# Second GEMM of a fused attention and two-MLP kernel: two passes of three row tiles instead of three passes of two, with a deeper ring of split inputs

### Which function is being tuned?

```python
def reference(**kw):
    attn = _attn_ref(q, k, v, cap)            # 2 batches, 12 heads, 448 tokens, head size 64, soft-capped softmax
    x = attn.transpose(0, 2, 1, 3).reshape(896, 768)
    h = x @ moe_w_in                          # 768 -> 2048   (first GEMM)
    g = np.maximum(0.01 * h, h)
    y = g @ moe_w_out                         # 2048 -> 768   (second GEMM)
    rms = np.sqrt(np.mean(y * y, axis=-1, keepdims=True) + 1e-06)
    yn = y / rms * rms_g
    gate, val = yn @ w_gate, yn @ w_val       # 768 -> 1536 each (third GEMM)
    return (gate / (1 + np.exp(-gate)) * val) @ w_out2   # fourth GEMM
```

### Which lines change?

The 768 rows of y are now made in two passes of three row tiles: rows 0, 1, 3 (six PSUM banks), then rows 2, 4, 5. A step is 18 matmuls, and there are 32 steps; g is split twice instead of three times. The last four steps of a pass run row by row, so that the first row tile is complete 48 matmuls before the pass's end and the second 24 before it. The ring of splits holds four steps; two of the four lie in tiles of `x_hi` and `x_lo` that the first GEMM has finished with. All weight tiles of the second GEMM are 384 columns wide instead of 256. At the entry of the third GEMM only P1 and P5 of the first unit come first; then P7, P6, P3 and P2 over column tiles 0 and 1, then over column tile 2, then the sum of squares (14 small matmuls instead of seven, since the last row's squares are multiplied apart and not added first), P4, and the next unit's P1. In VectorE's order `take_p5` of the second unit moves from before the square root into the second unit's place, behind the wait for the spread 1/rms. T2 is made from B22 and T1 in one operation instead of two. Beside this, in attention, `s_part` is one pair earlier and the last pair's reciprocal stands ahead of the normalising of the pair before it; and the early halves of the fourth GEMM's weights are lowered in two halves by GpSimd one unit later.

```diff
-    PASSES = KD // 2
-    STEPS = PASSES * N1
+    ROWS = [[0, 1, KH], [2, KH + 1, KH + 2]]
+    ROW_ORDER = ROWS[0] + ROWS[1]
+    ROW_BANK = {m: 2 * i for m, i in zip(ROW_ORDER, (0, 1, 2, 3, 0, 1))}
+    STEPS = 2 * N1
+    LATE = 4
...
+        def ring(i, b, beside, x):
+            return beside[:, cols(2 * (i % 4) + b)] if i % 4 < 2 else x[:, xs(((T2, T3), (B22, B21))[i % 4 - 2][b], KH - 1)]
...
                 if i < N1:
                     act.wait_ge(g_done, 4 * (f // 2 + 1))
-                if i > 1:
-                    act.wait_ge(prod_done, count[W_OUT + i - 2])
+                if i > 3:
+                    act.wait_ge(prod_done, count[W_OUT + i - 4])
+                elif i > 1:
+                    act.wait_ge(prod_done, W_OUT)
...
+            y_hi(B11, 2)
+            y_hi(T1, 2)
+            squares(2)
             y_hi(B22, 1)
             y_hi(B21, 1)
-            weight_hi(widx(U1 + 1, P5))
+            weight_hi(widx(U1, P6))
             y_hi(T2, 1)
             y_hi(T3, 1)
+            weight_hi(widx(U1, P3))
+            y_hi(T4, 1)
+            weight_hi(widx(U1, P2))
+            squares(KH + 1)
+            weight_hi(widx(U1, P4))
...
+            reciprocal(PAIRS - 1)
             normalise(PAIRS - 2)
             take_p5(0)
             combine(PAIRS - 2)
-            reciprocal(PAIRS - 1)
             normalise(PAIRS - 1)
...
-            second_half(KD - 2)
-            s_part(U1 + 1, P5)
-            second_half(KD - 1)
+            first_half(2)
+            y_lower(T1, 2)
+            second_half(KH + 1)
             t2_t3(1)
+            t4(1)
+            for blk in (T2, T3, T4):
+                y_lower(blk, 1)
+            second_half(KH + 2)
+            t2_t3(2)
+            t4(2)
             take_p5(U1)
...
-            take_p5(U1 + 1)
+            for blk in (T2, T3, T4):
+                y_lower(blk, 2)
+            s_parts(U1 + 1)
...
-            dve.wait_ge(r_bc_done, 2)
             for s in range(U1, UNITS):
                 if U1 < s < UNITS - 1:
                     s_parts(s + 1)
-                if s > U1 + 1:
+                if s > U1:
                     take_p5(s)
                 take_p7(s)
+                if s == U1:
+                    mean_square()
...
                 value_22(s)
+                if s == U1:
+                    inverse_root()
+                    dve.wait_ge(r_bc_done, 2)
...
+            for k in range(3):
+                for i in range(STEPS - LATE, STEPS):
+                    out_row(i, k)
 
             s = U1
-            pe.wait_ge(sq_done, 2 * (KD - 2))
-            pe.wait_ge(scaled_done, 2 * (KD - 2))
+            pe.wait_ge(sq_done, 8)
             product(s, P1)
             product(s, P5)
...
+            first, last_c = range(KH - 1), range(KH - 1, KH)
+            for j in (P7, P6, P3, P2):
+                product(s, j, first)
+            for j in (P7, P6, P3, P2):
+                product(s, j, last_c)
+            pe.wait_ge(acc_done, 2 * (KD - 1))
+            pe.wait_ge(sq_done, 2 * KD)
+            for t in range(TT):
+                pe.matmul(ps[:, 1, t:t + 1], sq_acc[:, t * 128:(t + 1) * 128], ones[:, 0:1], start=True, stop=False)
+                last = pe.matmul(ps[:, 1, t:t + 1], g[:, 22 * S + t * 128:22 * S + (t + 1) * 128], ones[:, 0:1],
+                                 start=False, stop=True)
+            last.then_inc(ss_done, 1)
+            product(s, P4)
             product(s + 1, P1)
-            pe.wait_ge(sq_done, 2 * KD - 1)
-            pe.wait_ge(scaled_done, 2 * KD)
+            pe.wait_ge(rinv_done, 1)
...
+            last.then_inc(rinv_spread, 1)
             product(s + 1, P5)
```

More of the change, by code:

```diff
@@ L483, in x_lo_parts, with add_squares @@
                                        ALU.subtract).then_inc(x_lo_done, 1)
[L485 to L489, removed]
+            def add_squares(m):
+                k = ROW_ORDER.index(m)
+                for b in range(B):
+                    pool.wait_ge(sq_done, 2 * k + b + 1)
+                    at_least(pool, acc_done, 2 * k + b - 1)
+                    pool.tensor_tensor(sq_acc[:, cols(b)], sq_acc[:, cols(b)], square_tile(m, b), ALU.add).then_inc(acc_done, 1)
             def y_lo(blk, c):
@@ L504, in _ @@
             x_lo_parts(PAIRS - 1)
-            for n in range(widx(1, 5), W_OUT + 5):
+            for n in range(widx(1, 5), W_OUT + 7):
                 weight_lo(n)
             pool.wait_ge(squares_zeroed, 1)
[L509 to L533, removed]
+            for i in range(4, STEPS):
+                weight_lo(W_OUT + i + 3)
+                if i == N1 - 1:
+                    add_squares(0)
+                    y_lo(B11, 0)
+                if i == N1 + 1:
+                    add_squares(1)
+                if i == N1 + 2:
+                    y_lo(B11, 1)
+                if i == N1 + 4:
+                    add_squares(KH)
+                if i == N1 + 5:
+                    y_lo(B22, 0)
+                    y_lo(B21, 0)
+            y_lo(B11, 2)
+            add_squares(2)
+            weight_lo(widx(U1, P6))
+            y_lo(B22, 1)
+            y_lo(B21, 1)
+            weight_lo(widx(U1, P3))
+            weight_lo(widx(U1, P2))
+            y_lo(B22, 2)
+            y_lo(B21, 2)
+            weight_lo(widx(U1, P4))
+            add_squares(KH + 1)
             def value_lo(k):
@@ L646, in _ @@
                     weight_hi(widx(s + 1, 6))
[L648 to L663, removed]
+            weight_hi(W_OUT + 5)
@@ new lines, in _ @@
+            weight_hi(W_OUT + 6)
+            g_hi(2)
+            g_hi(3)
+            for i in range(4, STEPS):
+                g_hi(i)
+                weight_hi(W_OUT + i + 3)
+                if i == N1 - 1:
+                    squares(0)
+                    y_hi(B11, 0)
+                    y_hi(T1, 0)
+                if i == N1:
+                    squares(1)
+                if i == N1 + 1:
+                    y_hi(B11, 1)
+                    y_hi(T1, 1)
+                if i == N1 + 3:
+                    squares(KH)
+                if i == N1 + 4:
+                    y_hi(B22, 0)
+                    y_hi(B21, 0)
+                if i == N1 + 5:
@@ L664, in _ @@
                     y_hi(T2, 0)
[L665 removed]
                     y_hi(T3, 0)
[L667 removed]
+                if i == N1 + 7:
                     y_hi(T4, 0)
[L669 to L674, removed]
+            y_hi(B11, 2)
+            y_hi(T1, 2)
+            squares(2)
             y_hi(B22, 1)
@@ L686, in _ @@
             y_hi(T4, 2)
+            squares(KH + 2)
+            for j in (P1, P5, P7, P6, P3):
+                weight_hi(widx(U1 + 1, j))
             act.wait_ge(ms_done, 1)
             act.activation(rms[:, 8:8 + TT], rms[:, 0:TT], ACT.Sqrt).then_inc(root_done, 1)
+            keep_p1(U1 + 1)
             act.wait_ge(rinv_spread, 1)
@@ L720, in _ @@
                     keep_p1(s)
-                for j in range(2 if s == U1 else 0, 5):
+                for j in range(0 if s > U1 else 5, 5):
                     weight_hi(widx(s + 1, j))
@@ L1273, in _ @@
-            for i in range(STEPS):
-                unit_out(i)
+                n, m = W_OUT + i, ROWS[q][k]
+                if k == 0:
+                    pe.wait_ge(w_lo_done, n + 1)
+                    pe.wait_ge(g_lo_done, 2 * i + 2)
+                w_c = slice(n % 7 * HALF + k * 128, n % 7 * HALF + (k + 1) * 128)
+                for w, x, beside, in_x in ((w_hi, "hi", ring_hi, x_hi), (w_hi, "lo", ring_lo, x_lo), (w_lo, "hi", ring_hi, x_hi)):
+                    for b in range(B):
+                        last = pe.matmul(ps[:, ROW_BANK[m] + b, 0:S], w[:, w_c], ring(i, b, beside, in_x),
+                                         start=(f == 0 and w is w_hi and x == "hi"), stop=(f == N1 - 1 and w is w_lo))
@@ new lines, in out_row @@
+                if k == 2:
+                    last.then_inc(prod_done, 1)
+                elif f == N1 - 1:
+                    last.then_inc(row_done, 1)
+            for taken in (c11_kept, u2_done, c22_done, c12_done, c21_done):
+                pe.wait_ge(taken, U1 - 1)
+            for i in (0, 1):
+                out_row(i, 0)
+                out_row(i, 1)
+            for taken in (c11_kept, u2_done, c22_done):
+                pe.wait_ge(taken, U1)
+            for i in (0, 1):
+                out_row(i, 2)
@@ new lines, in _ @@
+            for i in range(2, N1 - LATE):
+                for k in range(3):
+                    out_row(i, k)
+            for k in range(3):
+                for i in range(N1 - LATE, N1):
+                    out_row(i, k)
+            pe.wait_ge(c12_done, U1)
+            pe.wait_ge(c21_done, U1)
+            out_row(N1, 0)
+            pe.wait_ge(sq_done, 2)
+            out_row(N1, 1)
+            pe.wait_ge(sq_done, 4)
+            out_row(N1, 2)
+            for i in range(N1 + 1, STEPS - LATE):
+                for k in range(3):
+                    out_row(i, k)
```

(13 more changed lines are left out.)

243 lines of the change are left out of this document (97 added, 146 removed).

### What does the profiler show before the change?

One profiled execution on the slowest core, in us unless ns is written; L12 is line 12 of the kernel. 1 busy time (PEld: TensorE's weight loads), 2 busy tenths in 40 slices (PEclk: granted clock), 3 DMA queues, 4 the chain that ended last, 5 costly groups with the idle time before them and its releaser, 6 DMA issues.

```text
span 627.0 us, 7880 instructions
## 1 busy us (share of the span) xinstructions
PE 581.9 (93%) x2805; PEld 498.5 (80%) x2805; DVE 423.0 (67%) x550; ACT 278.3 (44%) x474; POOL 288.7 (46%) x254
## 2 busy tenths in 40 slices
PE   4996999979999999989988969899988889999998
PEld 3554555668899999977977758799978789999997
DVE  3258697668988774576488698988878887821110
ACT  5785787014333345565565445344434335421110
POOL 1006344356755533365456485756767765300000
PEclk9999899998999999999998979999989999999999
DMA  5266442121311221111121010411211112210001
GB/s 155 75 139 149 104 107 65 31 66 51 100 52 51 67 68 50 52 50 51 50 68 52 0 52 31 157 66 50 101 34 67 51 51 71 81 51 26 25 26 51
DMA packets 31014, 41.49 MB, mean 66 GB/s; under 512 B 17152, under 2 KB 18944, under 8 KB 30976
## 3 DMA queue, kind: packets, MB, share of 16 engines
q1 hardware_dynamic: 30976, 40.99, 22.3%
HBM read 38.15 MB, written 2.80 MB: 65 GB/s over the span
## 4 chain that ended last, share of the span: by engine, by line
PE 72%; DVE 16%; issue 5%; DMA 3%; ACT 3%; POOL 0%; SPq 0%; DVEq 0%; ACTq 0%
PE ps L1217 31%; PE ps L1269 14%; PE ps L1314 14%; PE ps L1168 7%; DVE ring_lo L939 4%; PE ps L1149 3%; PE ps L1172 2%; DVE s_sum L826 2%; DVE x_lo L1006 1%; PE ps L1153 1%; DVE s_sum L832 1%; DMA sums<-x_raw 1%; DVE a_t L848 1%; ACT probs L555 1%; DMA qk_raw<-in_qk 1%
## 5 line engine op out<-in xcount | busy, mean ns | idle before, releaser
L471 POOL TENSOR_TENSOR w_lo<-w_raw,w_hi 128x384 fp32r<-128x384 f32 (+1 forms) x108 | 115.6, 1073 | 141.6 <-ACT w_hi L578 141.0
L1217 PE MATMUL ps<-x_hi,w_hi 128*128 128x448 f32 x420 | 157.7, 376 | 19.4 <-DVE a_t L848 9.4
L1217 PE MATMUL ps<-x_hi,w_lo 128*128 128x448 f32 x420 | 156.1, 372 | 0.0
L1217 PE MATMUL ps<-x_lo,w_hi 128*128 128x448 f32 x420 | 156.0, 372 | 0.0
L471 POOL TENSOR_TENSOR w_lo<-s_sum,w_hi 128x384 fp32r<-128x384 f32 x80 | 90.7, 1145 | 59.1 <-ACT w_hi L578 59.0
L1217 PEld LDWEIGHTS ps<-x_hi,w_hi 128*128 128x128 f32 x420 | 80.4, 192 | 32.0 <-issue 23.2
L939 DVE TENSOR_TENSOR ring_lo<-g,ring_hi 128x448 fp32r<-128x448 f32 x96 | 67.8, 750 | 42.6 <-ACT ring_hi L598 41.5
L578 ACT ACTIVATE w_hi<-s_sum 128x384 fp32r<-128x384 f32 x80 | 41.6, 525 | 106.5 <-PE ps L1217 72.9
L1217 PEld LDWEIGHTS ps<-x_hi,w_lo 128*128 128x128 f32 x420 | 80.6, 192 | 6.8
L1217 PEld LDWEIGHTS ps<-x_lo,w_hi 128*128 128x128 f32 x420 | 80.6, 192 | 6.5
L598 ACT ACTIVATE ring_hi<-g 128x448 fp32r<-128x448 f32 x96 | 50.0, 570 | 48.4 <-PE ps L1269 48.4
(11 more groups left out here) (128 smaller groups left out, 847.7 us busy)
## 6 DMA issues: line engine op xcount, KB each, us to landing
w_raw<-in_w_in SPq DMA_DIRECT2D x16, 384.0 KB, 3.6
w_raw<-in_w_out SPq DMA_DIRECT2D x24, 256.0 KB, 2.6
qk_raw<-in_qk SPq DMA_DIRECT2D x12, 480.0 KB, 4.4
w_raw<-in_w_gate SPq DMA_DIRECT2D x12, 384.0 KB, 3.0
w_raw<-in_w_val SPq DMA_DIRECT2D x12, 384.0 KB, 3.6
w_raw<-in_w_out SPq DMA_DIRECT2D x8, 384.0 KB, 3.2
v_ones<-in_v SPq DMA_DIRECT2D x12, 224.0 KB, 3.6
recip_row<-recips SPq DMA_DIRECT2D x12, 224.0 KB, 4.4
```

Source lines behind the costliest of these rows:

```text
L471: pool.tensor_tensor(w_lo[:, c], source, w_hi[:, c].bitcast(F32), ALU.subtract).then_inc(w_lo_done, 1)
L1217: last = pe.matmul(ps[:, base(s) + BANK_OF[j], 0:S], w[:, w_c], x[:, xs(j, c)], start=(j in (P1, P5, P7, P6) and c == 0 and w is w_hi and ...
```

### How fast was the old version?

| what | value |
|---|---|
| median of three runs | 632.0 us (627.4 to 632.62) |
| profiled execution: its time, its span | 628.74 us, 627.0 us |
| TensorE matmul busy | 581.9 us, 93% |
| VectorE busy | 423.0 us, 67% |
| ScalarE busy | 278.3 us, 44% |
| GpSimd busy | 288.7 us, 46% |
| granted TensorE clock, mean | 0.98 of full speed |
| second GEMM's matmuls (L1269), start of the first and of the last | 227.6 and 357.8 us, 576 matmuls |

### What was expected?

The prediction took TensorE to bound the kernel, its matmuls following each other every 0.205 us. Its sum was 632 - 11 (second GEMM) - 2 (third GEMM's entry) - 1 (attention and fourth GEMM's halves) = 618 us, range 610 to 627.

### What happened to the run time?

The kernel now needs 4.0% less time.

The kernel after takes 604.99 us (median of four runs, 600.75 to 609.18) beside 630.79 us before (four runs, 627.4 to 632.62): a ratio of 0.9597, with a 95% interval of 0.9513 to 0.968, or 25 us less. Run again on another occasion it took 604.0 us beside 629.54, ratio 0.9575 (0.9502 to 0.9648). The forecast was 618 us with 610 to 627 as the range: the direction was right, the gain nearly twice as large as said.

What follows compares the result with a forecast made beforehand.

Steps and rivals of the forecast that it cites:

- the largest term: Second GEMM: 11 of about 12 us lost expected back.
- Second GEMM, 11 of 12 lost us to come back: Second GEMM: 576 matmuls need 118 us but run from 227.6 to 358.0; 11 of about 12 us lost return.
- the ring: Second GEMM: gives a split three steps of 3.7 us to be made, against one of 2.5 us.
- no new wait arises between the passes: Second GEMM: first four splits and the second pass's banks come free before they are needed.
- Fourth GEMM's weights in halves, "1 us" with attention: Fourth GEMM's halves: 1 us gained together with attention's reordering.
- Attention's order, the other part of that 1 us: Attention: reordering gains 1 us together with the fourth GEMM's halves.
- a possible loss of 4 us, at `take_p5`: First GEMM, in the strongest slower case (635 us): the earlier reciprocal holds P5's take by 4 us.
- Entry of the third GEMM, net 2 us of gain: Third GEMM's entry: most of some 7 us lost is covered, less added small matmuls and a new wait; net 2 us.
- The forecast's mechanism: Third GEMM's second unit: P5's take stands behind spread 1/rms and first unit's gates, so P3 waits 3 to 4 us.
- rows finished early: Third GEMM's entry: they cover most of some 7 us lost to a 3.7 us wait and a clock of 0.62.
- The sum of squares, 1.9 us more: Third GEMM's entry: 14 small matmuls more in two parts cost another 1.9 us.
- no wait for GpSimd ahead of it: Third GEMM's entry, in the strongest slower case (635 us): the sum of squares waits 3 us for GpSimd.

Runs made afterwards that it cites:

- the variant with 161.2 us for the stage: Kernel after with second unit's `take_p5` and third unit's sums ahead of the 1/rms wait, first unit's `take_p5` ahead of T4's last part: 598.78 us, ratio 0.9507.

### Why was the prediction too small?

The prediction said 14 us of gain, and some 25 were measured. The direction and the largest term were right. The failure is the smallest term: attention's reordering and the fourth GEMM's weight halves were put at 1 us together, without reading a wait from the profile for either. They are worth about 13 us, as much as the second GEMM. The main causes of the measured outcome are thus two: a second GEMM in which TensorE no longer waits (12.6 us, forecast), and four waits in the third GEMM that went when GpSimd's long operation was halved and its halves set apart (8.9 us, put at next to nothing).

- **Second GEMM, 11 of 12 lost us to come back: right.** It takes 117.8 us instead of 130.4, 12.6 us less, without a single wait. The reason given was only in part the right one. The prediction credited the ring, which gives a split three steps of time, and the smaller number of splits. With three-row passes, all steps done whole and splits held to two steps ahead, the stage took 124.6 us, so the wider pass brought 5.8 us; a ring of four added to that brought nothing (124.5 us), though in the three-pass kernel the ring alone brought 7.3 us (123.1 us). The rest, 6.6 us, came with the last four steps of a pass run row by row. The ring's worth here is that it makes this possible, since the splits of four steps must then stand at once. Without the row-by-row end TensorE stood 4.0 us at the turn of the passes, because the engines that split g had the first row's work ahead of it in their program order. The claim that no new wait arises between the passes is true only thanks to this.
- **Fourth GEMM's weights in halves, "1 us" with attention: the step that failed, measured at 8.9 us.** With this edit alone the kernel before took 620.27 us, ratio 0.9859 (0.9821 to 0.9897), and its third GEMM 169.8 us instead of 177.7. The cause is GpSimd holding VectorE: a lowering of 2.2 us over a whole tile stretched VectorE's first sum of weights from 0.55 to 2.19 us, the following sums took 1.2 to 1.4 us in turns with GpSimd, and `take_p5`, which must read P5's bank before P3 adds to it and stands behind them, kept TensorE waiting 1.8 to 1.9 us before P3 in each of four units. Halving the operation alone, or moving it alone between the weight tiles, left 0.9 to 1.1 us of each wait (623.7 and 624.26 us); the unit's delay did nothing (630.39 us). The page before already had the trail: 9.4 us of waits for `a_t`. The prediction read its waits from 215 to 400 us, a stretch that holds none of them. Part of the 8.9 us is the clock, and that part varies: in the profile before it fell behind one of the four waits, and in a variant with the same waits a unit later behind three.
- **Attention's order, the other part of that 1 us: 4 to 5 us.** Alone in the kernel before it gave 626.2 us, ratio 0.9921 (0.9891 to 0.9951); taken back in the kernel after it cost 4.2 us (608.16 against 604.0). A wait of 3.5 us in the first GEMM is gone with it; the last pair's sums go through memory, and their reciprocal now starts 6.6 us earlier. That the reciprocal did it, and not the sums of weights that the same edit moved, is read from the trace and was not tried apart. The prediction had the move only as a possible loss of 4 us, at `take_p5`; a new wait of 1.9 us for that operation stood in one profile of the kernel after and was 0.3 us in the other.
- **Entry of the third GEMM, net 2 us of gain: no gain to be seen.** The third GEMM takes 172.9 and 170.4 us against 169.8 us in the kernel before with the weight halves alone, so the new entry brings nothing or costs up to 3 us, and the third GEMM's length varies by as much with the clock alone. The forecast's mechanism is there: `take_p5` of the second unit, moved behind the spread 1/rms and the first unit's gates, makes TensorE stand 5.5 us before P3 where 3 to 4 were said, in a stretch with a clock of 0.72. Also, rows finished early do their part: with steps whole the stage took 177.6 us. What was missed is the four sums of weights between, which took 1.2 to 1.35 us each with GpSimd at work and not 0.55. With `take_p5` and these sums moved ahead, the stage took 164.2 us and the kernel 599.5 us. So the new entry is better than the old one once VectorE's order follows it.
- **The sum of squares, 1.9 us more: measured 1.3 us** (3.2 us instead of 1.92); there was no wait for GpSimd ahead of it. The clock was low behind it (0.72 from 360 to 366 us, an estimated 1.5 us), which the forecast had not; in the variant with 161.2 us for the stage it was not, so that the sum itself is the cause is not shown.

The measured terms, 12.6 for the second GEMM, 8.9 for the halves, 4 to 5 for attention's order and 0 to -3 for the entry, add up to 22 to 26 us; 25 were measured. One thing stays open: with the fourth GEMM's tiles lowered whole again the kernel after took 617.73 us, 13 us more. Its profiled run, the fastest of four (614.35 us), shows 10 of them, all in the third GEMM; what the other runs lost beyond that is not shown.

### What carries over to other kernels?

Read a reordering against every wait in the whole trace, not only in the stage that the change is named after; here two side edits of a few lines were worth as much as the new second GEMM. When a stage is freed of its waits by buffers, ask of each engine that fills them what stands ahead of the fill in its program order: with outputs that end together a ring of four was no better than one of two (124.5 and 124.6 us), and finishing them one by one, which that ring makes possible, took the stage to 117.8 us. On an engine that takes turns with another, keep single operations short and away from the moments where the other has a chain that TensorE waits for.

### What did the runs show of the hardware?

- GpSimd and VectorE did not overlap where both read two tensors from SBUF: 0.55 us alone, 1.2 to 1.4 us in turns with weight tiles of 384 columns, 2.19 us beside a tile of 768 (GpSimd's own operation of 384 columns took 1.0 us alone and 1.3 to 1.4 in turns). VectorE operations with one input in PSUM kept 0.61 us. The length of GpSimd's single operation counts and not only the sum: halved at the same place it left TensorE waits of 0.9 to 1.1 us instead of 1.8 to 1.9.
- The clock could fall even behind short stands: behind one of 2.4 us, matmuls started every 0.37 us instead of 0.205 (clock 0.67 from 350 to 355 us), the pace of the lower of its two levels. Behind waits of 1.8 to 1.9 us it fell sometimes, behind one of four in one kernel and three of four in another with the same waits (0.97 and 0.92 over 65 us). Behind two stands of 0.9 and 1.1 us it did not (1.00 from 346 to 360 us). So a wait on TensorE could cost more than its length: the stand of 4.0 us at the turn of the passes was followed by 2.5 us more of loss.
